# Moving one of four reciprocals one place earlier in VectorE's order (attention with top-32, then a Mish feed-forward)

### What does this kernel compute?

```python
def _attn_ref(q, k, v):                       # (4, 8, 576, 64) float32
    B, H, S, D = q.shape
    top_k = 32
    scale = 1.0 / np.sqrt(D)
    scores = scale * np.matmul(q, k.transpose(0, 1, 3, 2))
    kth = np.partition(scores, -top_k, axis=-1)[..., -top_k:-top_k + 1]
    mask = scores >= kth
    scores = np.where(mask, scores, -1000000000.0)
    scores = scores - np.max(scores, axis=-1, keepdims=True)
    attn = np.exp(scores)
    attn = attn / (np.sum(attn, axis=-1, keepdims=True) + 1e-09)
    return np.matmul(attn, v).astype(np.float32)

def _moe_ref(x, w_in, w_out):                 # x 2304x512, w_in 512x2048, w_out 2048x512
    h = x @ w_in
    sp = np.where(h > 20.0, h, np.log1p(np.exp(np.minimum(h, 20.0))))
    g = h * np.tanh(sp)
    return (g @ w_out).astype(np.float32)
```

### Which lines change?

The entry of INVERSE_AT for the fourth duo of a block (duos 3, 7, ... 71) goes from 32 to 31. With PER = 14, 32 is two duos on at place 4: behind both MATCH_REPLACE8 of the first round and ahead of its two MAX8. 31 is two duos on at place 3: between the two MATCH_REPLACE8. All instructions stay the same, in number and in shape. In the last duos there is no search left two duos on, and the order comes out as before.

```diff
-INVERSE_AT = (30, 26, 32, 32)
+INVERSE_AT = (30, 26, 32, 31)
 PER = 14
```

### What does the profiler show before the change?

The page is one execution under the profiler, slowest core; times in us unless marked ns, Lnnn a source line. Parts: engine busy times, 40 slices in busy tenths (PEclk is TensorE's granted clock), DMA queues, the critical chain, the costliest instruction groups (busy, mean ns, idle before and its releaser), DMA issues.

```text
span 754.7 us, 14092 instructions
## 1 busy us (share of the span) xinstructions
PE 714.8 (95%) x4952; PEld 560.2 (74%) x4952; DVE 699.2 (93%) x1512; ACT 583.9 (77%) x975; POOL 541.1 (72%) x698
## 2 busy tenths in 40 slices
PE   5687999999999999999999999999999999999998
PEld 2254778777878778787878787877787878787886
DVE  6999999999999999999999999999999999999400
ACT  4898877878878878787878787878787878787831
POOL 2777677868686868777776767686768686868743
PEclk9889999999999999999999999999999999999999
DMA  8531000031220000101110000012122000000000
GB/s 272 176 120 50 8 8 22 8 119 43 91 79 22 9 22 8 53 20 41 54 43 7 22 8 9 22 39 88 43 91 79 19 11 19 12 15 1 15 15 14
DMA packets 23397, 33.93 MB, mean 45 GB/s; under 512 B 2592, under 2 KB 11808, under 8 KB 23328
## 3 DMA queue, kind: packets, MB, share of 16 engines
q1 hardware_dynamic: 23328, 33.04, 13.9%
HBM read 28.31 MB, written 4.72 MB: 44 GB/s over the span
## 4 chain that ended last, share of the span: by engine, by line
PE 64%; POOL 18%; DVE 6%; issue 5%; ACT 4%; DMA 2%; SPq 0%; POOLq 0%; ACTq 0%
PE ps_u L461 17%; PE ps_y L503 10%; PE ps_u L466 8%; PE ps_s L411 7%; PE ps_s L392 6%; PE ps_y L507 5%; PE ps_o L439 5%; POOL p_sb L839 4%; PE ps_u L492 4%; POOL p_sb L854 4%; DVE p_sb L772 3%; POOL xT_lo L807 3%; POOL g_lo L822 3%; DVE top L779 2%; ACT x_sb L578 1%
## 5 line engine op out<-in xcount | busy, mean ns | idle before, releaser
L779 DVE MAX8 top<-p_sb 128x8 f32<-128x576 f32 x432 | 303.1, 741 | 0.0
L839 POOL TENSOR_TENSOR p_sb<-x_sb,p_sb 128x576 f32<-128x576 f32 x144 | 202.6, 1430 | 30.6 <-ACT p_sb L587 30.2
L772 DVE MATCH_REPLACE8 p_sb<-top,p_sb 128x576 f32<-128x576 f32 x288 | 211.0, 738 | 0.0
L854 POOL TENSOR_SCALAR p_sb<-p_sb,recip 128x576 f32<-128x576 f32 x144 | 106.6, 752 | 43.7 <-DVE recip L742 43.3
L503 PE MATMUL ps_y<-w_hi,g_hi 128*128 128x512 f32 x288 | 119.4, 415 | 0.0
L461 PE MATMUL ps_u<-win_hi,xT_hi 128*128 128x512 f32 x288 | 117.5, 408 | 0.3 <-ACT raw L650 0.3
L610 ACT ACTIVATE pT<-ps_s 128x512 f32<-128x512 f32 (+1 forms) x144 | 85.7, 650 | 41.5 <-PE ps_s L411 41.5
L578 ACT ACTIVATE x_sb<-ps_s 128x576 f32<-128x576 f32 x144 | 87.4, 645 | 37.5 <-PE ps_s L392 32.8
L503 PE MATMUL ps_y<-w_lo,g_hi 128*128 128x512 f32 x288 | 113.0, 392 | 0.0
L461 PE MATMUL ps_u<-win_lo,xT_hi 128*128 128x512 f32 x288 | 112.7, 391 | 0.0
L596 ACT ACTIVATE p_sb<-p_sb,neg_max 128x576 f32<-128x576 f32 x144 | 110.6, 769 | 0.4
(11 more groups left out here) (57 smaller groups left out, 987.2 us busy)
## 6 DMA issues: line engine op xcount, KB each, us to landing
v_sb<-v_in SPq DMA_DIRECT2D x32, 320.0 KB, 4.1
k_sb<-k_in SPq DMA_DIRECT2D x16, 288.0 KB, 3.6
q_sb<-q_in SPq DMA_DIRECT2D x69, 64.0 KB, 1.8
y_out<-y_sb SPq DMA_DIRECT2D x16, 256.0 KB, 2.0
g_tok<-w_in SPq DMA_DIRECT2D x5, 512.0 KB, 3.4
raw<-w_out SPq DMA_DIRECT2D x10, 256.0 KB, 3.4
pT<-w_in SPq DMA_DIRECT2D x3, 512.0 KB, 5.1
y_sb<-w_out SPq DMA_DIRECT2D x6, 256.0 KB, 2.6
```

The lines of the kernel that those rows point to most:

```text
L772: dve.match_replace(out=left[:, t, :], in_to_replace=best[:, t, EIGHT * r:EIGHT * r + EIGHT], in_values=x[t] if r == 0 else left[:, t, :], ...
L779: dve.max(best[:, t, EIGHT * r + EIGHT:EIGHT * r + 2 * EIGHT], left[:, t, :]).then_inc(found, 1)
L839: pool.tensor_tensor(p, x_sb[:, s % XS, t, :], p, ALU.subtract).then_inc(arg_ready, 1)
L854: pool.tensor_scalar(p, p, recip[:, s % TS, t:t + 1], 1.0, ALU.mult, ALU.mult).then_inc(p_ready, 1)
```

### How long did it take before?

| | before |
|---|---|
| time of the three runs | 756.47, 757.27, 758.0 us |
| profiled execution, its own time | 756.47 us |
| profiled execution, its span | 754.7 us |
| PE busy | 714.8 us (95%) |
| DVE busy | 699.2 us (93%) |
| ACT busy | 583.9 us (77%) |
| POOL busy | 541.1 us (72%) |
| granted TensorE clock | 0.991 |

### Faster or slower?

The kernel now needs 0.76% more time.

| | before | after |
|---|---|---|
| time, median of six runs each | 757.75 us (756.47 to 759.07) | 763.65 us (762.44 to 764.8) |
| ratio of the times | | 1.0076, 95% interval 1.0061 to 1.0089 |
| profiled execution, its own time | 756.47 us | 761.98 us |
| profiled execution, its span | 754.7 us | 760.2 us |
| granted TensorE clock | 0.991 | 0.996 |

The kernel got slower by 5.9 us at the median, and by 5.5 us between the two profiled executions. TensorE's clock isn't behind it: the granted clock was a little higher in the slower of these two.

What follows compares the result with a forecast made beforehand. The prediction took VectorE, busy 155.00 of 155.00 us, to set the pace where the change acts. Fifteen blocks each paying a 0.43 us wait add 6.5 us, giving 763.7 us, range 759.5 to 766.0.

Steps and rivals of the forecast that it cites:

- the row sums would come too late for the earlier place: VectorE at the new place, 408.06, before GpSimd's addition ends at 408.44: waits 0.38 us, some 0.43 us with the signal.
- nothing comes back for the earlier reciprocal: GpSimd's multiplication starts at 409.03, right behind its neg_max, though the reciprocal is called at 408.79: GpSimd's own order holds it.
- the delay is handed on through GpSimd's limit: GpSimd's limit at 415.92 needs VectorE's list; VectorE 0.4 us late makes the chain to TensorE's transposes (419.99) 0.4 us late.
- the engines were in a fixed step already before: Phase locked between engines: the places recur at the same distance 194 and 272 us later, so the wait returns in every block.
- 15 blocks pay: Of 17 fourth duos with a search two duos on, 15 count as in step; the first two are mixed with weight loading.
- The sum, 15 x 0.43 = 6.5 us: Total added time: 15 fourth duos in step, each with a 0.43 us VectorE wait, giving 763.7 us.
- The strongest way to the other side: TensorE and GpSimd keep their own pace, VectorE pays 0.4 us once: 757.6 us; 0.10 was given for within 0.2%.

### Why the kernel got slower, and why the prediction of that was right

**The cause.** VectorE, which had not a moment to spare (155.00 us busy in a stretch of 155.00 us), is made to wait for row sums that GpSimd hasn't finished: about 0.36 us in each of the blocks 2 to 16, counted from 0 to 17. The delay is handed round a loop through all four engines and back, and that loop, longer than VectorE's own work, sets the pace. From there to the end of the dense part the reciprocals of the fourth duos are 39.18 us apart on average (136.74 to 685.28 us in 14 blocks), for 38.82 before (137.07 to 680.50 us). That makes 14 x 0.365 = 5.1 us, and with the first such block (39.14 us for 38.82) 5.4 us of the 5.5 us between the two spans.

**Why it is paid in every block and not once.** The wait runs round a loop. After the change, between the reciprocal at 411.02 us and the same point of the next block:

| part of the loop | us | the wait that ends as it starts |
|---|---|---|
| VectorE, from the reciprocal to the end of the next duo's list (411.02 to 418.78), and the signal | 7.85 | 0.27 us, for GpSimd |
| GpSimd: limit, neg_max, split of the attention output, multiplication, to the start of TensorE's transposes (418.87 to 422.93) | 4.06 | 0.48 us, for VectorE |
| TensorE, to the end of a product of the feed-forward that ScalarE waits for (422.93 to 444.77) | 21.84 | 1.15 us, for GpSimd |
| ScalarE: Mish, two copies, table load, two exponentials, to GpSimd's addition (405.60 to 410.77, read one block earlier) | 5.17 | 1.84 us, for TensorE |
| GpSimd's addition and the signal, to the reciprocal | 0.25 | 2.63 us, for ScalarE |
| sum | 39.17 | |

The hand-over to ScalarE, which the view of the chain doesn't show:

```profile
405.63 1.03 ACT L636 ACTIVATE g_tok<-ps_u 128x1024 f32<-128x1024 f32 x1 [1.84 <-PE ps_u L466]
```

Pieces that follow each other from one point to the same point of the next block add up to the period in any case. What makes this a loop is that each part starts as its engine's wait for the part ahead ends, and that no part has an idle gap inside. VectorE's own work is 38.81 us a block. With the reciprocal one place later VectorE's part of the loop is 0.73 us shorter, the loop comes to 38.44 us, and VectorE sets the pace with some 0.37 us of room; at the earlier place the loop does.

**The proof is in TensorE's work.** With the change in place, two matmuls a block (0.46 us) left out of TensorE's part of the loop brought the time from 763.65 back to 757.55 us (from a ratio of 1.0076 to the kernel before to one of 0.9996), and VectorE's 18 waits to 4. Left out of the kernel before, the same two matmuls moved it by 0.12% (757.26 us, ratio 0.9988, interval 0.9975 to 1.0). So the exponential isn't late for a reason of its own: it comes when TensorE's stretch lets it, and a loop of 39.17 - 0.46 = 38.71 us lies below VectorE's 38.81.

**What it is not.** It isn't the place between two MATCH_REPLACE8 as such: with the third duo's reciprocal moved there, where the sums are ready 0.8 to 1.0 us ahead, the time was unchanged (ratio 1.0, interval 0.9982 to 1.0018). It isn't a fixed price of a wait either: with the fourth duo's reciprocal one place earlier still, the time was 786.1 us.

**Step by step.**

- That the row sums would come too late for the earlier place: right. The prediction took 0.38 us from one block and 0.43 us with the signal; 0.35 us was measured in the corresponding block and 0.36 us on average. It took the distance from the kernel before, where it was not fixed (the sums were ready 0.23 to 0.48 us ahead of the reciprocal in blocks 2 to 16, less than the 0.73 us by which it was moved). Once the loop sets the pace, the wait is what the loop is longer than VectorE's own work: 39.17 - 38.81 = 0.36 us.
- That nothing comes back for the earlier reciprocal: right. The multiplication starts behind GpSimd's neg_max (411.57 behind 411.38 + 0.21), before as after.
- That the delay is handed on through GpSimd's limit: the trace shows it (0.47 to 0.52 us of wait for VectorE's list in each of the 15 blocks, where before it mostly had none), TensorE's wait for the multiplication that follows grew from 0.77 to 1.15 us, and the loop above closes with it. No run showed it by itself: putting the split of the attention output ahead of the limit on GpSimd, which was to loosen this link, made ScalarE's penalty wait 1.67 us for its limit and cost 8.6 us, with the change and without. This link is read from the trace, not proved by a run.
- That the engines were in a fixed step already before: only nearly so. That was read from three blocks which happened to look alike. Over seven blocks (253.05 to 524.54 us) GpSimd's addition for the fourth duo came at 38.78 us a block and gained 0.03 us a block on VectorE, until one block of 39.01 us set it back. The trace offers a reason: the chain that ended last in the kernel before runs round TensorE, ScalarE and GpSimd without VectorE, in 38.77 us (transposes at 381.22 and again at 419.99). Two rounds of nearly the same length, this one and VectorE's 38.81 us, look like one.
- That 15 blocks pay: right. In the first two the sums were ready 0.85 and 0.45 us ahead of the new place, and they paid nothing.
- The sum, 15 x 0.43 = 6.5 us, stands against 5.5 us in the profiles and 5.9 us in the medians. The term that was mis-sized is the wait, 0.43 us for a measured 0.36. That the 763.7 us met the measured 763.65 us nearly to the point is partly luck: the median of the kernel before had come out 0.5 us higher by then, at 757.75 us. Over all runs on record (32 of the kernel before beside the experiments, 30 of the changed one) the medians are 758.4 and 763.6 us, 5.3 us apart.
- The strongest way to the other side, a delay that is paid once and a time of 757.6 us, would have needed room in the loop. With 0.46 us less work on TensorE there was room, and the time was 757.55 us.

### What carries over to other kernels?

When an engine is full without a gap, ask of every small instruction whether its input is there at the place where the engine comes by, and read it from the end of the producer, not from the consumer's start: 0.4 us too early cost 0.8% of this kernel, and nothing was gained, since the consumer had another instruction to do first. Then follow the delay once round. If it comes back to its own input through stretches without a gap on the other engines, it is paid in every round, and the price of a round is the length of the loop minus the full engine's own work. When a link is to be cut for a test, look first at who else waits for what is moved, and run the cut on the unchanged kernel too.

### What did the runs show of the hardware that was not expected?

With the fourth duo's reciprocal two places ahead of where it was in the kernel before, TensorE's wait ahead of the transposes grew to 1.9 us in most blocks, and in eight of 15 blocks the period was 1.6 us longer. In all eight the granted clock fell behind that wait, to 0.57 to 0.65 on average over four microseconds. In the one whose rows are shown the matmuls of 128x512 started 0.43 us apart (0.63 us in their rows) in place of 0.23 us. In the other seven blocks waits of 1.74 to 1.96 us left the clock at 1.00. The stretch from the transposes to the next scores took 5.47 us where the clock fell and 3.84 us where it didn't, a difference as large as that of the periods. So some 13 us of the 28 us that this kernel took more (786.1 us for 758.3 us) came from the clock and not from the wait itself, and the price of a wait of VectorE wasn't linear once TensorE idled that long. In the kernel after the change, with waits of 1.0 to 1.6 us there, the clock was 1.00 from 80 to 760 us.

The Trainium skill, "TensorE: Matmul & The Clock Gate", section "What's actually happening", says that the throttled state is the default and that activity releases it. The trace agrees in so far as the lower clock showed behind a gap in TensorE's work and went back to 1.00 in the dense stretch behind it (in the block shown 0.57 from 437.09 to 441.09 us, then 1.00). Why one gap of 1.9 us brought it on and another didn't, no run here shows.
